# Attention for two heads in plain fp32 instead of split fp32r, with transposes in two row halves and a new order of loads

## The chip, the cores and the metric

The kernel runs on one core of one Trainium2 chip. The metric is device microseconds from one execution of the whole program; the time before is the median of 3 runs, 1116.57 us (1115.66 to 1118.41). One execution was profiled; it took 1115.46 us, and its span from the first to the last instruction is 1113.7 us.

## The reference

Three parts follow one another. Attention with a computed bias, for 4 batches, 8 heads, 576 positions and head size 64:

```python
scores = scale * np.matmul(q, k.transpose(0, 1, 3, 2))
...
scores = scores + bias.transpose(2, 0, 1)[None, :, :, :]
scores = scores - np.max(scores, axis=-1, keepdims=True)
attn = np.exp(scores)
attn = attn / (np.sum(attn, axis=-1, keepdims=True) + 1e-09)
return np.matmul(attn, v).astype(np.float32)
```

The bias comes from a small network of 32 hidden units on the distance of two positions, and does not depend on the batch. Then a bilinear layer on the 2304 tokens, `h = a * b @ w3`, `h @ w_out`, with `a = x @ w1` and `b = x @ w2`. Last a mixture of 8 experts, of which each token uses the one with the largest logit.

## The kernel before

The program is four stages behind one another, each a block that all engines finish before the next begins: the bias is computed and written to memory, attention, the bilinear layer, the experts. Only attention changes its work.

Attention handles 16 pairs of heads (`PAIRS`), two heads of one batch at a time. `c` counts the four groups of two heads, and within a group the four batches follow; a group shares its bias tiles. A pair has 5 steps `qt`, four of 128 query rows and a last one of 64 rows (`ST`). In the last step both heads' 64 rows are stacked into one tile of 128, so each vector operation on it counts once instead of twice.

Products of fp32 numbers are made here from fp32r operands: each number is split into a high part (a rounded copy made by ScalarE, ACT in the profile) and a low part (the difference, by VectorE, DVE). TensorE (PE) multiplies the parts and adds up. For the scores the high and the low part of q are stacked on the 128 partitions (`q2`), so a head of size 64 fills the array, against `k2h` and `k2l`; the values `v2` carry their two parts side by side, and the output's halves are added afterwards (`out`).

The work is software pipelined, in an order written out by hand in each engine's `pair`. In step i:

- PE: `turn(i)` transposes the normalized probabilities of step i (9 transposes, into `psT` and a part of `psO`), some of the steps do a piece of `mix` (probabilities times values, table `MIX`), and `scores(i+3)` comes last. In the steps of `PREP`, q and k of the next pair are transposed in between (`prep`).
- ACT: `hi(i)` copies the transposed probabilities out of PSUM as high parts, then `exp(i+2)` for both heads, and the first half of `out`.
- DVE: `sums` and `invert` of step i+1, `add_bias(i+2)` for both heads (it adds the bias and finds the row's extreme), then `lo(i)`, the low parts.
- GpSimd (POOL): `norm(i+1)` multiplies both heads' exponentials by the inverse sums, and in steps 3 and 4 the low parts of v.
- SyncE (SP): issues all loads in one order, waiting for the buffers with semaphores: `load` (q and k of a pair), `load_values` (v), `next_bias` (the bias tiles of the next group, one query tile at a time).

The buffers `t`, `prob`, `rsum` exist twice (step i uses one, step i+1 the other), `psS` holds the scores of both heads of one step, `psT` one step's transposes.

## Time and profile before

| | |
|---|---|
| median of 3 runs | 1116.57 us |
| profiled execution, its own time | 1115.46 us |
| its span | 1113.7 us |
| mean granted TensorE clock | 0.968 of 2.4 GHz |
| PE busy | 1018.3 us (91%) |
| DVE busy | 591.9 us (53%) |
| ACT busy | 548.1 us (49%) |
| POOL busy | 328.4 us (29%) |
| attention, first transpose to the next stage's first copy | 125.06 to 479.60 us |

The shares are means over four stages with different limits, so the table alone says little on attention. The page's second part cuts the span into 40 slices of 27.8 us, each digit the busy share in tenths:

```profile
PE   3899689999999999889999999999839999999996
...
DVE  7787488998998898863121212121285412531123
ACT  3566388888888888842212121212125523532233
POOL 4000155555555555611111120202141222212121
PEclk7899899999999999999999999999959999999998
```

Attention lies in slices 5 to 17: there PE, DVE and ACT are all at 8 or 9 tenths. Behind it, DVE and ACT are mostly idle and PE is the only busy engine. PEclk is the TensorE clock granted, in tenths of 2.4 GHz.

### The profile page before, as it was taken

How to read it: one execution, taken by the hardware profiler on the slowest of the kernel's cores; microseconds unless marked ns; L12 is line 12 of the kernel's file. 1: busy time of each engine (PE TensorE's matmuls, PEld its weight loads, DVE VectorE, ACT ScalarE, POOL GpSimd, SP SyncE). 2: the span in 40 equal slices, each digit the busy share in tenths (PEclk: the TensorE clock that was granted, in tenths of full speed). 3: DMA queues.
4: the chain of work that ended last, by engine and by line, in shares of the span. 5: the costliest groups of instructions: out<-in, count | busy, mean ns of one | idle time of the engine just before them, and what ended most of it. 6: DMA issues, size and time to landing. Idle time of an engine off the chain costs nothing. (4 is left out here: it accounts for less than half of the span.)

```text
span 1113.7 us, 20156 instructions
## 1 busy us (share of the span) xinstructions
PE 1018.3 (91%) x6053; PEld 858.5 (77%) x6054; DVE 591.9 (53%) x1309; ACT 548.1 (49%) x1141; POOL 328.4 (29%) x377
## 2 busy tenths in 40 slices
PE   3899689999999999889999999999839999999996
PEld 1355578878778888889989898989727887888875
DVE  7787488998998898863121212121285412531123
ACT  3566388888888888842212121212125523532233
POOL 4000155555555555611111120202141222212121
PEclk7899899999999999999999999999959999999998
DMA  7342523532542542140000000013008331641110
GB/s 249 137 170 99 171 65 77 138 95 63 129 108 60 126 117 64 38 116 19 10 20 9 19 9 28 0 60 119 29 11 338 119 116 50 210 152 38 47 35 28
DMA packets 137444, 97.13 MB, mean 87 GB/s; under 512 B 103548, under 2 KB 111868, under 8 KB 137406
## 3 DMA queue, kind: packets, MB, share of 16 engines
q1 hardware_dynamic: 133886, 85.91, 25.9%
q0 software_dynamic: 3520, 10.75, 2.9%
q8 instruction: 19, 0.31, 0.1%
q14 instruction: 19, 0.16, 0.0%
HBM read 76.30 MB, written 21.12 MB: 87 GB/s over the span
## 5 line engine op out<-in xcount | busy, mean ns | idle before, releaser
L489 POOL TENSOR_TENSOR prob<-t,rinv 128x576 f32<-128x576 f32 x144 | 162.7, 1149 | 152.2 <-DVE rinv L626 143.9
L834 POOL TENSOR_TENSOR hlo<-prod,hhi 128x384 fp32r<-128x384 f32 x48 | 49.1, 1024 | 254.0 <-ACT hhi L853 254.0
L520 ACT ACTIVATE t<-t,tmin 128x576 f32<-128x576 f32 x144 | 111.2, 772 | 4.5 <-DVE tmin L597 2.0
L597 DVE CUSTOM_DVE_ANT_0 t<-psS,bias_t 128x576 f32<-128x576 f32 x144 | 107.5, 747 | 8.6 <-issue 4.3
L892 DVE TENSOR_TENSOR prod<-left,psS 128x384 f32<-128x384 f32 x48 | 26.6, 554 | 155.7 <-PE psS L945 155.7
L1305 DVE TENSOR_TENSOR htl<-psT,hth 128x512 fp32r<-128x512 f32 x42 | 28.9, 690 | 145.9 <-ACT hth L1183 145.9
L690 PE MATMUL psS<-k2h,q 128*128 128x288 f32 x320 | 94.4, 314 | 10.3 <-DVE tmin L597 8.2
L527 ACT ACTIVATE pth<-psT 128x512 fp32r<-128x512 f32 (+1 forms) x160 | 85.0, 553 | 22.8 <-PE psT L706 20.8
L608 DVE TENSOR_TENSOR ptl<-psT,pth 128x512 fp32r<-128x512 f32 (+1 forms) x160 | 95.5, 629 | 1.3 <-ACT pth L527 0.6
L706 PE MATMUL psT<-ident,prob 128*128 128x128 f32 (+1 forms) x640 | 82.4, 268 | 10.9 <-POOL prob L489 8.4
L690 PE MATMUL psS<-k2l,q 128*128 128x288 f32 x320 | 88.5, 296 | 0.0
L945 PE MATMUL psS<-xhi,whi 128*128 128x384 f32 x384 | 82.5, 336 | 2.7 <-DVE xhi L879 2.7
L706 PEld LDWEIGHTS psT<-ident,prob 128*128 128x128 f32 (+1 forms) x640 | 63.9, 140 | 25.9 <-issue 25.5
L945 PE MATMUL psS<-xhi,wlo 128*128 128x384 f32 x384 | 82.0, 334 | 0.0
L945 PE MATMUL psS<-xlo,whi 128*128 128x384 f32 x384 | 81.9, 334 | 0.0
L853 ACT ACTIVATE hhi<-prod 128x384 fp32r<-128x384 f32 x48 | 25.2, 526 | 108.2 <-DVE prod L892 108.2
L690 PEld LDWEIGHTS psS<-k2h,q 128*128 128x128 f32 x320 | 60.3, 189 | 18.1 <-DVE tmin L597 14.3
L945 PEld LDWEIGHTS psS<-xhi,whi 128*128 128x128 f32 x384 | 67.6, 188 | 2.9 <-DVE xhi L879 2.9
L945 PEld LDWEIGHTS psS<-xlo,whi 128*128 128x128 f32 x384 | 67.9, 188 | 0.1
L945 PEld LDWEIGHTS psS<-xhi,wlo 128*128 128x128 f32 x384 | 68.0, 188 | 0.0
L185 ACT ACTIVATE hid<-bias_t,b1c 128x576 f32<-128x576 f32 (+17 forms) x72 | 50.1, 747 | 34.8 <-PE psS L278 34.4
L1293 DVE TENSOR_TENSOR ewl<-xT,ewh 128x1024 fp32r<-128x1024 f32 x44 | 51.3, 1220 | 28.4 <-ACT ewh L1168 27.7
(209 smaller groups left out, 2209.9 us busy)
## 6 DMA issues: line engine op xcount, KB each, us to landing
xT<-in_moe_w SPq DMA_DIRECT2D x56, 512.0 KB, 5.9
bias_scratch<-bias_t SPq DMA_DIRECT2D x12, 886.5 KB, 4.2
qraw<-in_q SPq DMA_DIRECT2D x64, 128.0 KB, 2.4
kraw<-in_k SPq DMA_DIRECT2D x64, 128.0 KB, 2.4
bias_t<-bias_scratch SPq DMA_DIRECT2D x16, 288.0 KB, 3.1
x_scratch<-x SPq DMA_DIRECT2D x18, 256.0 KB, 2.0
vraw<-in_v SPq DMA_DIRECT2D x32, 128.0 KB, 2.3
bias_t<-bias_scratch SPq DMA_DIRECT2D x16, 256.0 KB, 3.7
```

What stands on the lines that cost most here:

```text
L185: act.activation(hid[:, m % 2, k, 0:n], dist[:, 0:n], ACT.Relu, bias=b1c[:, 0:1], scale=slope[:, r:r + 1]).then_inc(hid_act, 1)
L489: pool.tensor_tensor(prob[:, w, to, :], t[:, w, e, :], rinv[:, w, e:e + 1].broadcast_to([P, S]), ALU.mult).then_inc(normed, 2 // units(qt))
L520: act.activation(t[:, w, e, :], t[:, w, e, :], ACT.Exp, bias=tmin[:, w, e:e + 1], scale=-1.0, accum_out=rsum[:, w, e:e + 1]).then_inc(expe ...
L527: last = act.activation(pth[:, e, :, qt * P:qt * P + r], psT[:, e, :].rearrange("p (k q) -> p k q", q=P)[:, :, 0:r], ACT.Copy)
L597: dve.tensor_tensor_reduce(out=t[:, w, e, :].rearrange("p (a j) -> p a j", a=2), in0=psS[:, e, :].rearrange("p (a j) -> p a j", a=2)[:, :, ...
L608: last = dve.tensor_tensor(ptl[:, e, :, c], psT[:, e, :].rearrange("p (k q) -> p k q", q=P)[:, :, 0:r], pth[:, e, :, c].bitcast(F32), ALU. ...
L690: last = pe.matmul(psS[:, e, s * 512:s * 512 + HS], q2[:, par, h, c], k[:, par, h, s * HS:(s + 1) * HS], start=(z == 0), stop=(z == len(op ...
L706: last = pe.transpose(psT[:, e, kt * P:kt * P + r], p[rows[e], 1 if tail else e, WHOLE[e] + kt * P:WHOLE[e] + (kt + 1) * P], a.ident[rows[ ...
L834: pool.tensor_tensor(hlo[:, f, :], prod[:, f % 2, :], hhi[:, f, :].bitcast(F32), ALU.subtract).then_inc(h_lo, 1)
L945: last = pe.matmul(o, w[:, i, k, f * P:(f + 1) * P], x[:, k, :], start=(z == 0), stop=(z == len(ops) - 1))
L1293: dve.tensor_tensor(wl[:, k, i, :], wraw[:, i, :], wh[:, k, i, :].bitcast(F32), ALU.subtract).then_inc(w_lo, 1)
L1305: dve.tensor_tensor(htl[:, s * 4:s * 4 + 4, :], psHT[:, s, :].rearrange("p (k n) -> p k n", k=4), hth[:, s * 4:s * 4 + 4, :].bitcast(F32), ...
```

## The change

Attention is written anew with the same pairs, steps and lead times. Scores, transposes and the product with v use plain fp32 operands; high and low parts, and the instructions that make them, are gone (`hi`, `lo`, `split_v`, `pv_lo`, the POOL subtractions). The two heads of a pair are handled side by side in one array: for the scores each head uses 64 rows of the array (`q2[rows]`, `k2[rows]`), for the product with v each head uses 64 columns (`psO[e * D:...]`). Transposes take the upper and the lower 64 query rows apart (`upper_turn`, `lower_turn`), 18 small ones per full step in place of 9, the upper half into the two banks of `psAX`, the lower half into `psB`. ACT then copies out the upper half (`keep`), DVE the lower. q, k and v have two load buffers each (`par`), q and k of a pair take 10 loads where they took 12, and the loads of q, k and v may start a pair earlier; in the groups behind the first, the q and k loads of two pairs are issued ahead of the bias tiles, and the first v loads behind them. The exponentials of step 4 are normalized in three pieces in place of one. `scores` now waits for `add_bias` of both heads before either head starts. `exp`, `add_bias`, the two small instructions of `sums` and the other three stages are as before.

```diff
-def load_qk(sp, a, b, c):
-    for raw, src in ((a.qraw, a.q), (a.kraw, a.k)):
-        for e in range(2):
-            at = e * ST if raw is a.qraw else 0
-            whole = src[b, 2 * c + e, 0:(QT - 1) * P, :].rearrange("(t p) d -> p t d", p=P)
-            tail = src[b, 2 * c + e, (QT - 1) * P:S, :]
-            for w in range(2):
-                sp.dma_start(raw[:, 0:QT - 1, e, w, :], whole).then_inc(a.qk_in, 16)
-            sp.dma_start(raw[at:at + ST, QT - 1, e, :, :], tail.unsqueeze(1).broadcast_to([ST, 2, D])).then_inc(a.qk_in, 16)
+def load_qk(sp, a, b, c, par):
+    for e in range(2):
+        src = a.q[b, 2 * c + e]
+        sp.dma_start(a.qraw[:, par, 0:QT - 1, e, :], src[0:(QT - 1) * P, :].rearrange("(t p) d -> p t d", p=P)).then_inc(a.qk_in[par], 16)
+        sp.dma_start(a.qraw[e * ST:(e + 1) * ST, par, QT - 1, e, :], src[(QT - 1) * P:S, :]).then_inc(a.qk_in[par], 16)
+    src = a.k[b, 2 * c]
+    sp.dma_start(a.kraw[:, par, 0:QT - 1, 0, :], src[0:(QT - 1) * P, :].rearrange("(t p) d -> p t d", p=P)).then_inc(a.qk_in[par], 16)
+    sp.dma_start(a.kraw[0:ST, par, QT - 1, 0, :], src[(QT - 1) * P:S, :]).then_inc(a.qk_in[par], 16)
+    src = a.k[b, 2 * c + 1]
+    sp.dma_start(a.kraw[0:ST, par, 0, 1, :], src[S - ST:S, :]).then_inc(a.qk_in[par], 16)
+    sp.dma_start(a.kraw[ST:P, par, 0, 1, :], src[0:P - ST, :]).then_inc(a.qk_in[par], 16)
+    sp.dma_start(a.kraw[:, par, 1:QT - 1, 1, :], src[P - ST:S - P, :].rearrange("(t p) d -> p t d", p=P)).then_inc(a.qk_in[par], 16)
+    sp.dma_start(a.kraw[0:ST, par, QT - 1, 1, :], src[S - P:S - ST, :]).then_inc(a.qk_in[par], 16)
...
-    q2 = sb("q2", [P, 2, 2, SP_], F32R)
-    k2h, k2l = sb("k2h", [P, 2, 2, S], F32R), sb("k2l", [P, 2, 2, S], F32R)
-    v2 = sb("v2", [P, 2, QT, 2, 2 * D], F32R)
+    q2, k2 = sb("q2", [P, 2, SP_], F32), sb("k2", [P, 2, S], F32)
+    HQ = P // 2
     t = sb("t", [P, 2, 2, S], F32)
     tmin = sb("tmin", [P, 2, 2], F32)
-    prob = sb("prob", [P, 2, 2, S], F32)
-    pth, ptl = sb("pth", [P, 2, QT - 1, S], F32R), sb("ptl", [P, 2, QT - 1, S], F32R)
-    pxh, pxl = sb("pxh", [P, S], F32R), sb("pxl", [P, S], F32R)
+    prob = sb("prob", [P, 2, 2 * S], F32)
+    FULL = 2 * (QT - 1)
+    SLOTS = FULL + 2
+    pt = sb("pt", [P, 2, SLOTS, S], F32)
...
+    psB, psO = a.psTO[:, 0, :], a.psTO[:, 3, :]
+    psAX = a.psTO[:, 1:3, :].rearrange("p b n -> p (b n)")[:, 0:SLOTS * HQ]
+    psA, psX = psAX[:, 0:FULL * HQ], psAX[:, FULL * HQ:SLOTS * HQ]
...
-    MIX = {0: (-1, 1, 0), 1: (-1, 1, 1), 3: (0, 0, 0), 4: (0, 0, 1)}
-    PREP = {0: (0, 1), 1: (2, 3)}
-    FIRST = [psS[:, 0, :], psS[:, 1, :], psT[:, :, :].rearrange("p b n -> p (b n)"), a.psO[:, :, :].rearrange("p b n -> p (b n)")]
-    def bank(e, final):
-        return psS[:, e, :] if final else psO
+    upper_x, mixed, o_ev = sem("upper_x"), sem("mixed"), sem("o_ev")
+    MIX = {0: (1, 1, (0,)), 1: (1, 1, (1, 2)), 2: (1, 1, (3, 4)), 3: (0, 0, (0, 1, 2)), 4: (0, 0, (3, 4))}
+    DONE = {2: (1, 1), 4: (0, 0)}
...
                 n = c * B + b
-                sp.wait_ge(prep_tr, n * 4)
-                load_qk(sp, a, b, c)
+                if not (isinstance(n, int) and n < 2):
+                    sp.wait_ge(prep_tr, n * 2 - 2)
+                load_qk(sp, a, b, c, b % 2)
...
             with sp.Fori(1, H // 2) as c:
                 load(0, c)
+                load(1, c)
+                for qt in range(QT):
+                    if qt == 2:
+                        load(2, c)
+                    next_bias(c, qt)
                 load_values(0, c)
-                for qt in range(2):
-                    next_bias(c, qt)
-                load(1, c)
-                for qt in range(2, QT):
-                    next_bias(c, qt)
-                load_values(1, c)
-                for b in range(2, B):
-                    load(b, c)
+                load(3, c)
+                for b in range(1, B):
                     load_values(b, c)
...
+                if qt < QT - 1:
+                    for e in range(2):
+                        pool.tensor_tensor(prob[:, w, e * S:(e + 1) * S], t[:, w, e, :], rinv[:, w, e:e + 1].broadcast_to([P, S]), ALU.mult).then_inc(normed, 1)
+                    return
+                pool.tensor_tensor(prob[0:ST, w, 0:S], t[0:ST, w, 0, :], rinv[0:ST, w, 0:1].broadcast_to([ST, S]), ALU.mult).then_inc(normed, 1)
+                pool.wait_ge(normed, n * NORMS + 2 * qt + 1)
+                pool.tensor_tensor(prob[ST:P, w, 0:S - ST], t[ST:P, w, 0, ST:S], rinv[ST:P, w, 0:1].broadcast_to([ST, S - ST]), ALU.mult).then_inc(normed, 1)
+                pool.tensor_tensor(prob[ST:P, w, S:S + ST], t[ST:P, w, 0, 0:ST], rinv[ST:P, w, 0:1].broadcast_to([ST, ST]), ALU.mult).then_inc(normed, 1)
...
+            def prep_q(n, par):
+                act.wait_ge(prep_tr, n * 2 + 1)
+                act.activation(q2[:, par, :].rearrange("p (t h i) -> p h t i", h=2, i=HQ),
+                               psS[:, 0, :].rearrange("p (h z) -> p h z", h=2)[:, :, 0:QT * HQ].rearrange("p h (t i) -> p h t i", i=HQ),
+                               ACT.Copy, scale=-SCALE).then_inc(q_ok, 1)
...
+            def keep(n, par, qt):
+                act.wait_ge(turned, n * 2 * QT + 2 * qt + 2)
+                if qt < QT - 1:
+                    act.activation(pt[:, par, :, qt * P:qt * P + HQ], psAX.rearrange("p (k q) -> p k q", q=HQ), ACT.Copy).then_inc(ptA_ok, 1)
+                else:
+                    act.activation(pt[:, par, 0:QT - 1, qt * P:S], psA[:, 0:(QT - 1) * HQ].rearrange("p (k q) -> p k q", q=HQ), ACT.Copy).then_inc(ptA_ok, 1)
...
+            def out(n, grp):
                 c0, c1 = GROUPS[grp]
-                act.wait_ge(mixed, n * 4 + grp * 2 + e + 1)
-                if final:
-                    act.wait_ge(o_ev, n * 4 + grp * 2 + e)
-                act.activation(pv_lo[:, 0:c1 - c0], bank(e, final)[D:P, 0:c1 - c0], ACT.Copy).then_inc(o_lo, 1)
-            def split_v(n, par):
-                act.wait_ge(v_in, (n + 1) * 64)
-                for rows, tiles, heads in VPARTS:
-                    act.activation(v2[rows, par, tiles, heads, 0:D], vraw[rows, tiles, heads, :], ACT.Copy).then_inc(v_hi, 1)
+                act.wait_ge(mixed, n * 2 + grp + 1)
+                hold(act, a.passed)
+                act.activation(xT[:, ds(n * S + c0, c1 - c0)], psO[:, 0:c1 - c0], ACT.Copy).then_inc(o_ev, 1)
...
+            def prep_k(n, par):
+                dve.wait_ge(prep_tr, n * 2 + 2)
+                dve.tensor_copy(k2[:, par, 0:S - ST].rearrange("p (t h i) -> p h t i", h=2, i=HQ),
+                                psS[:, 1, :].rearrange("p (h z) -> p h z", h=2)[:, :, 0:(QT - 1) * HQ].rearrange("p h (t i) -> p h t i", i=HQ))
+                dve.tensor_copy(k2[:, par, S - ST:S], psS[:, 1, (QT - 1) * HQ:QT * HQ]).then_inc(k_ok, 1)
...
+            def keep(n, par, qt):
+                if qt < QT - 1:
+                    dve.wait_ge(turned, n * 2 * QT + 2 * qt + 1)
+                    dve.tensor_copy(pt[:, par, 0:FULL, qt * P + HQ:(qt + 1) * P], psB.rearrange("p (k q) -> p k q", q=HQ)).then_inc(ptB_ok, 1)
                 else:
-                    rows = slice(0, P) if qt < QT - 1 else slice(ST, P)
-                    dve.tensor_tensor(pxl[rows, c], psX[rows, 0:r], pxh[rows, c].bitcast(F32), ALU.subtract).then_inc(lo_ok, 1)
+                    dve.wait_ge(turned, n * 2 * QT + 2 * qt + 2)
+                    dve.tensor_copy(pt[:, par, QT - 1:FULL, qt * P:S], psB[:, 0:(QT - 1) * HQ].rearrange("p (k q) -> p k q", q=HQ))
+                    dve.tensor_copy(pt[0:ST, par, FULL, qt * P:S], psX[0:ST, 0:HQ])
+                    dve.tensor_copy(pt[ST:P, par, FULL, qt * P:S], psX[ST:P, HQ:P]).then_inc(ptB_ok, 1)
...
+                raw = (qraw, kraw)[j]
                 for tt in range(QT):
-                    r = rows_of(tt) if j % 2 else P
-                    last = pe.transpose(buf[:, tt * P:tt * P + r], raw[0:r, tt, e, :, :].rearrange("p w d -> p (w d)"), a.ident[0:r, 0:r])
+                    for h in range(2 if tt < QT - 1 or j == 0 else 1):
+                        rows = slice(h * HQ, (h + 1) * HQ)
+                        last = pe.transpose(psS[:, j, h * 512 + tt * HQ:h * 512 + (tt + 1) * HQ], raw[rows, par, tt, :, :].rearrange("p e d -> p (e d)"), a.ident[rows, rows])
...
-                ops = [(h, k) for h in ((e,) if units(qt) == 2 else (0, 1)) for k in (k2h, k2l)]
                 for s in range(2):
-                    for z, (h, k) in enumerate(ops):
-                        last = pe.matmul(psS[:, e, s * 512:s * 512 + HS], q2[:, par, h, c], k[:, par, h, s * HS:(s + 1) * HS],
-                                         start=(z == 0), stop=(z == len(ops) - 1))
-                last.then_inc(scored, 2 // units(qt))
+                    for e in range(2):
+                        rows = slice(e * D, (e + 1) * D)
+                        last = pe.matmul(psS[:, e, s * 512:s * 512 + HS], q2[rows, par, c], k2[rows, par, s * HS:(s + 1) * HS], start=True, stop=True)
+                        if s == 1:
+                            last.then_inc(scored, 1)
...
+                def upper_turn(z, at):
+                    return pe.transpose(psAX[:, z * HQ:(z + 1) * HQ], p[upper, at:at + P], a.ident[upper, upper])
+                def lower_turn(z, at):
+                    return pe.transpose(psB[:, z * HQ:(z + 1) * HQ], p[lower, at:at + P], a.ident[lower, lower])
+                def lower_last():
+                    pe.wait_ge(upper_x, step + 1)
                     hold(pe, a.passed)
+                    return pe.transpose(psX[:, HQ:P], p[lower, S - ST:S + ST], a.ident[lower, lower])
...
+                for kt in range(QT - 1):
+                    upper_turn(kt, kt * P)
+                    lower_turn(kt, kt * P)
+                pe.wait_ge(normed, norms(n, qt, 1))
+                hold(pe, a.passed)
+                upper_turn(FULL, S - ST).then_inc(upper_x, 1)
+                for kt in range(QT - 1):
+                    last = lower_turn(QT - 1 + kt, S + ST + kt * P)
+                    upper_turn(QT - 1 + kt, S + ST + kt * P)
+                last.then_inc(turned, 1)
+                lower_last().then_inc(turned, 1)
...
+                    pe.wait_ge(v_in[par], (n // 2 + 1) * 16 * V_LOADS)
+                    if not (isinstance(n, int) and n == 0 and grp == 0):
+                        pe.wait_ge(o_ev, n * 2 + grp)
+                for kt in tiles:
+                    if kt < QT - 1:
+                        for e in range(2):
+                            pe.matmul(psO[e * D:(e + 1) * D, 0:c1 - c0], vraw[:, par, kt, e, :], pt[:, par, e * (QT - 1) + kt, c0:c1], start=(kt == 0), stop=False)
+                        continue
+                    whole = (c1 - c0) // P * P
+                    for e in range(2):
+                        last = pe.matmul(psO[e * D:(e + 1) * D, 0:whole].rearrange("d (t h i) -> d t h i", h=2, i=HQ), vraw[:, par, kt, e, :],
+                                         pt[:, par, FULL:SLOTS, c0:c0 + whole].rearrange("p h (t z) -> p t h z", z=P)[:, :, :, 0:HQ], start=False, stop=(c1 < S))
+                    if c1 == S:
+                        for e in range(2):
+                            last = pe.matmul(psO[e * D:(e + 1) * D, whole:c1 - c0], vraw[:, par, kt, e, :], pt[:, par, FULL, c0 + whole:c1], start=False, stop=True)
...
+                        if qt == 0 and not last:
+                            pe.wait_ge(q_ok, n + 2)
+                            pe.wait_ge(k_ok, n + 2)
+                        else:
+                            for e in range(2):
+                                pe.wait_ge(biased, (n * QT + qt + 2) * 2 + e + 1)
+                        scores(*later(n, par, qt, 3))
...
```

On PE, at the first step of a pair in the loop, from the transposes of q to the first transposes of the next step (`psS<-ident,qraw` is the transposing of q, `psS<-k2h,q` a score product, `prob` the probabilities). Before:

```order
L679 MATMUL psS<-ident,qraw 128x128 x5
L740 REGISTER_ALU
L679 MATMUL psS<-ident,kraw 128x128 x4
L679 MATMUL psS<-ident,kraw 128x64
L723 ISA
L727 MATMUL psO<-pth,v 128x320 x4
L727 MATMUL psO<-pxh,v 128x320
L727 MATMUL psO<-ptl,v 128x320 x4
L727 MATMUL psO<-pxl,v 128x320
L747 ISA
L690 MATMUL psS<-k2h,q 128x288
L690 MATMUL psS<-k2l,q 128x288
```

After the change:

```order
L606 MATMUL psS<-ident,qraw 128x64 x10
L696 REGISTER_ALU
L606 MATMUL psS<-ident,kraw 128x64 x9
L671 ISA
L673 ISA
L677 MATMUL psTO<-pt,vraw 64x320 x2
L703 REGISTER_ALU
L620 MATMUL psS<-k,q 128x288 x4
L642 REGISTER_ALU
L631 MATMUL psTO<-ident,prob 128x64
```

All of q and k is now transposed in this step (before, the second head followed a step later), only one tile of the product with v stands behind it, and the scores are four products of 288 columns for both heads.

On DVE, in a step without transposing of q and k (`t,tmin<-psS,bias_t` is `add_bias`, `ptl` and `pxl` are the low parts, `pt` the probabilities). Before:

```order
L621 TENSOR_SCALAR rinv<-rsum 128x2
L626 RECIPROCAL rinv<-rinv 128x2
L597 ISA t,tmin<-psS,bias_t 128x576
L597 ISA tmin 128x1
L608 TENSOR_TENSOR ptl<-psT,pth 128x4x128 x2
L615 TENSOR_TENSOR pxl<-psO,pxh 128x128
```

After the change, in the first step of a pair:

```order
L578 RECIPROCAL rinv<-rinv 128x2
L555 ISA t,tmin<-psS,bias_t 128x576
L555 ISA tmin 128x1
L555 ISA t,tmin<-psS,bias_t 128x576
L555 ISA tmin 128x1
L565 COPY pt<-psTO 128x8x64
L541 COPY k<-psS 128x2x4x64
L543 COPY k<-psS 128x64
```

One copy stands where two subtractions and a small one stood, and the copy of k comes behind it.

On SP, in the loop over the groups. Before, the values of the group's first pair were loaded ahead of its bias tiles:

```order
L437 REGISTER_ALU
L357 DMA vraw<-in_v 128x4x64
L358 DMA vraw<-in_v 64x64
L357 DMA vraw<-in_v 128x4x64
L358 DMA vraw<-in_v 64x64
L441 ISA
L350 ISA
L350 DMA bias_t<-bias_scratch 128x576
```

After the change, they come behind the last bias tile, and the loads of q of the group's last pair behind them:

```order
L351 DMA bias_t<-bias_scratch 64x64
L351 ISA
L351 DMA bias_t<-bias_scratch 64x512
L358 DMA vraw<-in_v 128x4x64
L359 DMA vraw<-in_v 64x64
L358 DMA vraw<-in_v 128x4x64
L359 DMA vraw<-in_v 64x64
L426 ISA
L329 ISA
L329 DMA qraw<-in_q 128x4x64
```

## Rows read from the trace of the kernel before

**Rows 1.** Busy time of each engine over one pair of heads.
```profile
core 0: us, PE busy (x) PEld busy (x) DVE busy (x) ACT busy (x) POOL busy (x), PEclk, DMA share, GB/s
311.27:332.72 21.45, 19.99 (x148) 17.30 (x147) 19.35 (x54) 18.41 (x47) 12.00 (x12) 1.00 0.33 75
```

**Rows 2.** Timeline of PE: start, duration, instructions, idle time before.
```profile
303.64 0.72 PE L727 MATMUL psO<-pth,v 128*128 128x256 f32 x4
...
304.89 0.30 PE L690 MATMUL psS<-k2h,q 128*128 128x288 f32 x1
...
310.56 0.63 PE L706 MATMUL psT<-ident,prob 128*128 128x128 f32 x4 [0.52 <-POOL prob L489]
...
311.27 0.74 PE L679 MATMUL psS<-ident,qraw 128*128 128x128 f32 x5
...
332.72 0.74 PE L679 MATMUL psS<-ident,qraw 128*128 128x128 f32 x5
```

**Rows 3.** Timeline of PE: the ten transposes of a 64-row step.
```profile
306.04 0.52 PE L706 MATMUL psT<-ident,prob 64*128 64x64 f32 x7
306.34 0.22 PE L708 MATMUL psT<-ident,prob 64*64 64x64 f32 x1
...
306.46 0.22 PE L714 MATMUL psO<-ident,prob 64*128 64x64 f32 x1
```

**Rows 4.** Timeline of PE in the bias stage: plain fp32 in four column quarters.
```profile
64.38 0.72 PE L278 MATMUL psS<-hid,w2n 128*32 128x304 f32 x8
65.03 1.20 PE L303 MATMUL psO<-wout_hi,w3t_lo 128*128 128x512 f32 x4
...
99.17 1.06 PE L278 MATMUL psS<-hid,w2n 128*32 128x512 f32 x8
100.16 1.66 PE L303 MATMUL psO<-wout_lo,w3t_hi 128*128 128x512 f32 x6
```

**Rows 5.** Groups of instructions by line and shape: count, busy us, mean ns.
```profile
L509 ACT ACTIVATE q<-psS 128x640 fp32r<-128x640 f32 x31 | 21.8, 705 | 19.0 <-PE psS L679 18.7
L527 ACT ACTIVATE pth<-psT 128x256 fp32r<-128x256 f32 x32 | 12.1, 378 | 0.4
L903 DVE COPY x<-psO 128x512 f32<-128x512 f32 x18 | 12.4, 692 | 75.9 <-PE psO L957 75.9
L608 DVE TENSOR_TENSOR ptl<-psT,pth 128x256 fp32r<-128x256 f32 x32 | 13.2, 413 | 0.1
L584 DVE TENSOR_TENSOR k2l<-psS,k2h 128x64 fp32r<-128x64 f32 x15 | 3.2, 214 | 0.0
```

**Rows 6.** Timeline of DVE, ACT and POOL.
```profile
299.92 0.17 DVE L621 TENSOR_SCALAR rinv<-rsum 128x2 f32<-128x2 f32 x1 [0.80 <-ACT t L520]
300.40 0.76 DVE L597 CUSTOM_DVE_ANT_0 t<-psS,bias_t 128x576 f32<-128x576 f32 x1
...
304.60 0.78 ACT L520 ACTIVATE t<-t,tmin 128x576 f32<-128x576 f32 x1
...
305.29 0.19 ACT L520 ACTIVATION_READ_ACCUMULATOR t<-t,tmin 128x1 f32 x1
...
308.02 2.25 POOL L489 TENSOR_TENSOR prob<-t,rinv 128x576 f32<-128x576 f32 x2 [1.29 <-DVE rinv L626]
```

**Rows 7.** Timeline of SP's issues of loads.
```profile
246.48 0.38 SPq L357 DMA_DIRECT2D vraw<-in_v  x1
...
248.18 0.49 SPq L358 DMA_DIRECT2D vraw<-in_v  x1
...
305.00 5.25 SPq L350 DMA_DIRECT2D bias_t<-bias_scratch  x9
```

**Rows 8.** Issues of bias tiles during attention: count, size, us to landing.
```profile
bias_t<-bias_scratch SPq DMA_DIRECT2D x14, 256.0 KB, 3.7
```

**Rows 9.** Timeline of PE: first transposes and first scores of attention.
```profile
125.06 1.30 PE L679 MATMUL psS<-ident,qraw 128*128 128x128 f32 x5 [5.19 <-PEq L131]
...
129.84 0.61 PE L690 MATMUL psS<-k2h,q 128*128 128x288 f32 x1
```

285 lines of the change are left out of this document (91 added, 194 removed).

## Prediction

> **What bounds the kernel now.** I read the page's slices first: attention is the one stage the change touches, and there PE, DVE and ACT all stand at 8 to 9 tenths. So I took the time of one pair of heads. The same transposes of q start at 311.27 and at 332.72 [rows 2], 21.45 us apart, and in that stretch PE is busy 19.99, DVE 19.35, ACT 18.41 and POOL 12.00 us at full clock [rows 1]. Three engines share the bound: to win, all three must lose work, and the chain of waits that links them must get shorter. The third view is the timeline, for single durations and for the gaps between engines.
>
> **Costs of the new PE work.** The scores before were 8 fp32r products of 288 columns a step, from 304.89 [rows 2] to the next transposes at 306.04 [rows 3], 1.15 us. Plain fp32 doesn't occur in attention except as transposes, but in the bias stage it does, four matmuls in the four column quarters of the array: 304 columns take 0.65 us (64.38 to 65.03) and 512 take 0.99 (99.17 to 100.16) [rows 4]. That is 0.34 us for 208 columns, 1.64 ns a column (four cycles at 2.4 GHz), plus 0.15 us per visit, and the four quarters cost this once, so they run side by side. Two column halves (the product with v) should do so as well: 1.64 ns times 256 + 320 columns times 5 tiles is 4.7 us a pair. It is 9.4 if they run one after the other. Before, one head's product on 256 columns took 1.25 us (303.64 to 304.89) [rows 2].
>
> Row halves side by side are seen only in the transposes of the 64-row step. The program has four of L706, then L708, then four more of L706, but seven L706 start before L708 [rows 3]: the second head, in the lower rows, runs beside the first. Ten take 0.42 us from first to last start, and 0.22 more to end. Part of this is a late start of the second half; I take 0.04 us each, between 0.03 and 0.05. So 18 transposes cost 0.72 + 0.22, 0.95 us with rounding up. Scores of a full step, two heads in two row halves, 2 times 288 columns: 0.94 us if side by side, 1.88 if not. I take 0.94.
>
> A pair then costs PE: 101 transposes at 0.04, 4.0; scores 5 x 0.94 = 4.7; product with v 4.7; and a fixed 0.15 us each time PE goes from row halves to column halves or back (11 times, 1.65). Sum 15.1.
>
> The 0.15 us is what the Trainium skill says too: "TensorEngine Tiling (Array Packing)", section Key Properties, says that a change of tiling mode drains TensorE. It speaks against this change, since attention now alternates every step; without it the sum would be 13.4, with it 15.1.
>
> "TensorE: Matmul & The Clock Gate", Part 3, of the Trainium skill gives a measured 3.07 times for four row tiles, not 4. By that share a pair of halves would gain 1.5 instead of 2 and the scores and products with v would cost 3.1 us more a pair; rows 4 show no such loss for columns, and no row tells of fp32 scores.
>
> **The other engines, per pair.** DVE: `sums` plus the gap to the next instruction 0.48 (299.92 to 300.40), `add_bias` 0.76 and its read-out 0.8 together [rows 6]; a copy of 512 from PSUM 0.69, of 256 about 0.41, of 64 about 0.21 [rows 5]. So 5 x 0.48 + 9 x 0.8 + 4 x 0.69 + (0.41 + 2 x 0.21) + (0.69 + 0.21 for k) = 14.1 us, from 19.35. ACT: the exponentials 0.88 each (304.60 to the end of 305.29's read-out) [rows 6], nine are 7.9; four copies of 640 elements at 0.705 and one of 256 at 0.38, q 0.705 [rows 5], two outputs of about 0.4: 12.6, from 18.41. POOL: a full step is 2.25 [rows 6], four are 9.0; step 4 in three pieces, 576, 512 and 64 wide. The first should cost half of 2.25, the others by their widths, 2.5 in all with the waits between. Sum 11.5. No engine is above 15.1.
>
> **The chain that sets the period.** Through the double buffers, step i hands to step i+2. Transposes of i end; ACT copies the upper half (0.705) and does both exponentials (1.76); DVE does `sums` (0.48) and `add_bias(i+3)` for both heads (1.6), which PE now awaits whole; then scores (0.94) and the transposes of i+2 (0.95). With five handovers of 0.05 us the hop is 6.7 us. The handover from POOL is longer: it ends at 310.27 [rows 6] and PE starts at 310.56 [rows 2], 0.29. Beside the hop lies the way over POOL: sums 0.38 and 0.1, 2.25, 0.29 and the second half of the transposes 0.62, which is 6.2 with ACT's part. Over two pairs the chain visits each step once:
> 0 to 2: 6.7, plus q's copy between the exponentials 0.7, plus two mode changes 0.3 (step 4's scores use the whole array): 7.7.
> 1 to 3: `add_bias` once instead of twice; the way over POOL decides: 6.2.
> 2 to 4: one exponential, three short normalizations: 5.6.
> 3 to 0: 6.7.
> 4 to 1: a short copy (minus 0.3), but k of the next pair: `keep` 0.69, the copies of k 0.9, before the scores: 8.0.
> Sum 34.2, so 17.1 us a pair. That is above every engine's sum, so waits are the new bound, with PE 2 us below it.
>
> **Loads.** SP takes 2.19 us for the four loads of v (246.48 to the end of 248.18's), 0.55 each, and 5.25 for nine of bias, 0.58 each [rows 7]. A pair needs 14 loads, 7.9 us, and a quarter of 15 bias loads: 10 us of 17, enough on average. At a change of group it bunches up. SP waits for the last product of two pairs before, then issues v (2.2), q and k twice (10 x 0.58 = 5.8 each), bias 0 and 1 (1.75 each), q and k again (5.8), bias 2 (1.75): 24.9 us, and landing 3.7 from the last issue [rows 8], 28. `add_bias` wants this tile seven steps of 3.4 us and some 1.8 us within a step later, 25.8 us. That is 2.2 us of stall at each of 3 changes of group, 7 us in all. It is 0 if a load's issue takes 0.5 us and 13 if it takes 0.65. Before, this queue had 21.45 us a pair and I count no stall.
>
> **Start.** Before, 20 transposes of 128 columns stand ahead of the first scores, 4.78 us (125.06 to 129.84) [rows 9], where the page's clock row has 8 tenths. After, 19 of 64 columns in two halves, about 1.2, and a copy of k of 0.9. I take 2 us saved, 0 to 3.
>
> **Sum.** 16 x (21.45 - 17.1) = 69.6, plus 2, minus 7: 64.6 us off the profiled execution's 1115.46 gives 1051. Its span is 1113.7, 1.8 less, and the median of the runs 1.1 above it, within their own spread, so I forecast 1051.
>
> **The rivals.**
> Row halves take turns in fp32 scores. For it: no row shows fp32 products in row halves, only transposes. Against: transposes overlap [rows 3]. PE's sum rises by 4 x 0.94 to 18.9 and the chain by about 1.9; PE decides, 19.3 a pair: 16 x 2.15 = 34, with start and loads 1086.
> No halves overlap at all, and the kernel is slower: the product with v costs 9.4, PE's sum is 15.1 + 3.8 + 4.7 = 23.6 us. It decides as soon as the sum is over 21.45, that is from 6.4 us of lost overlap a pair; 16 x 2.2 = 35 more and 5 for loads: 1155. Against it are rows 3 and 4, both.
> The chain is shorter than I add it up, because handovers overlap and transposes of q and k hide under others' work. Then PE's 15.1 decides, 15.3 a pair: 98 saved, 1020 with some stall of loads.
> The forecast's own ends: with 0.05 us a transpose (0.2 a hop) and handovers of 0.1 instead of 0.05 (0.25 a hop), two and a half hops a pair cost 1.1 more, 18.2 a pair; with 13 us of stall 1075. With 0.03 and no cost of handovers it is 16.0, and 1025 without stall. Both ends at once are unlikely on either side.
>
> **Numbers.** Forecast (chain of about 17 us a pair) 0.78, its own range 1030 to 1072; serial row halves 0.08; engine bound 0.08; no overlap at all 0.04; anything else 0.02, half of it slower. About 0.3% (3 us) is what a measurement of this kernel can tell from no change. The three first cases are all faster: 0.94; slower 0.05; the same 0.01. The range 1028 to 1078 leaves out both cases of serial halves and most of the engine-bound one.
>
> **What would show it.** A pair takes 16.5 to 17.8 us from one transposing of q to the next. The four score matmuls of a step start in twos, and take 0.95 us to the next transposes; if 1.9, the first rival. The product with v takes 0.42 or 0.52 us a tile. PE is busy below nine tenths in attention, waiting mostly for `add_bias`. DVE waits for a bias load once or twice in each later group. ACT's copy of 640 takes 0.7. The prediction is wrong if the period is under 16 or over 18.5, or if another stage than attention moves by over 3 us.

## The result: 1078 us, faster by 3.5%, and 27 us above the forecast

The changed kernel takes 1078.28 us (median of 4 runs, 1074.81 to 1079.1), the kernel before 1116.12 beside it (4 runs). The ratio is 0.9654, 95% interval 0.9626 to 0.9681. The forecast was 1051 with a range of 1028 to 1078. So the sign was right, the measured median lies 0.3 us beyond the range's upper end, and 37.8 of the 65 us came.

The profiled execution has a span of 1076.9 us (before 1113.7). These are the parts of its page that answer to those shown of before: busy times, then tenths in 40 slices of 26.9 us.

```profile
PE 967.8 (90%) x6613; PEld 765.7 (71%) x6614; DVE 475.9 (44%) x1053; ACT 436.2 (41%) x821; POOL 319.1 (30%) x361
...
PE   2899688889798899899999999999559999999996
...
DVE  7788265666566567451212121211574513521123
ACT  3566155556556466331212121211314524522333
POOL 5000065556556566220212111111412122221121
PEclk7899889999989899999999999999779999999998
```

In attention (slices 5 to 17, the last in part) DVE and ACT fell from 8 or 9 tenths to mostly 5 or 6. PE stands between 7 and 9 behind the first of these slices. What before did not have is a granted clock (PEclk) under 9 tenths in the middle of attention, in slices 12 and 14.

All of the difference is in attention. The timeline shows the next stage's first copies (start, length). The first row is of the kernel after, the second of e1, a kernel of the experiments below:

```profile
442.36 1.15 ACT L798 ACTIVATE whi<-qraw 128x512 fp32r<-128x512 f32 x2 [0.29 <-PEq L420]
```

```profile
418.66 1.15 ACT L811 ACTIVATE whi<-qraw 128x512 fp32r<-128x512 f32 x2 [0.28 <-PEq L420]
```

Before it was 479.60. From there to the end of the span it is 634.1 us before, 634.5 after and 634.4 in e1. Attention ends 37.2 us earlier, the span is 36.8 shorter: nothing is won behind it. In e1 attention ends 23.7 us earlier still.

**One pair.** The time from one pair's transposes of q to the next's is uneven now, which it was not before. In order it is 13.5, 18.5, 19.8, 21.0, 20.6, 18.8, 17.3, 19.1, 20.9, 18.5, 18.8, 19.2, 21.1, 18.8 and 17.4 us. Busy time of the engines in three of these, with the granted clock in the third column from the end:

```profile
core 0: us, PE busy (x) PEld busy (x) DVE busy (x) ACT busy (x) POOL busy (x), PEclk, DMA share, GB/s
...
177.10:198.10 21.00, 17.25 (x187) 11.85 (x184) 12.12 (x37) 11.48 (x26) 11.43 (x11) 0.92 0.22 50
237.50:254.90 17.40, 16.10 (x189) 11.07 (x187) 12.17 (x38) 11.21 (x27) 11.30 (x12) 1.00 0.08 17
313.50:332.30 18.80, 17.49 (x188) 12.12 (x185) 12.11 (x38) 11.15 (x27) 11.23 (x12) 0.91 0.07 16
```

The middle one is an undisturbed pair: 17.4 us (forecast: 17.1), where [rows 1] have 21.45, DVE at 12.2 from 19.35, ACT at 11.2 from 18.41. The last one waits for no load, but has a stretch at 1.2 GHz (0.91 of full speed on average), and takes 1.4 us more. The first has both. Its wait stands in the timeline, where PE stood idle for 3.15 us until `load`'s last transfer of k had landed. The scores behind it, already in the next pair, ran at 1.2 GHz again, 2.29 us for the eight records instead of 1.24:

```profile
188.14 0.52 SPq L359 DMA_DIRECT2D vraw<-in_v  x1
...
195.56 0.47 SPq L338 DMA_DIRECT2D kraw<-in_k  x1
...
197.88 0.52 PE L606 MATMUL psS<-ident,qraw 64*128 64x64 f32 x10 [3.15 <-DMA kraw<-in_k]
...
199.68 2.29 PE L620 MATMUL psS<-k,q 64*128 64x288 f32 x8 [0.32 <-DVE k L543]
```

The table of waits from 120 to 450 us (us in total, times, longest) has two waits for a DMA, and the same table of before has none:

```profile
PE psS L606 <- DMA kraw<-in_k: 10.7, 4, 3.1
...
DVE t L555 <- DMA bias_t<-bias_scratch: 5.7, 2, 2.9
```

There is a third wait for a bias tile, at the first change of group:

```profile
217.59 0.76 DVE L555 CUSTOM_DVE_ANT_0 t<-psS,bias_t 128x576 f32<-128x576 f32 x1 [2.48 <-POOL prob L471]
```

The profile puts it down to POOL. But the tile's last load landed at 217.23 us, 0.36 us ahead of this start, and in the two waits of the table it is 0.36 us as well (293.42 to 293.78, 371.00 to 371.36). So DVE waited for bias tiles for 8.2 us in all. PE in turn stood idle behind these three waits for 2.8, 3.2 and 3.2 us, up to 218.50, 294.69 and 372.27.

### The profile page after: what moved, and what is told of

Its sections match the earlier page's. It is cut to its first block and busy times, and to the rows that moved or that the text cites. A ratio compares the mean times of both kernels' runs of the same rounds, so it can differ in the third digit from the quotient of the medians.

```text
span 1076.9 us, 20024 instructions
## 1 busy us (share of the span) xinstructions
PE 967.8 (90%) x6613; PEld 765.7 (71%) x6614; DVE 475.9 (44%) x1053; ACT 436.2 (41%) x821; POOL 319.1 (30%) x361
## 5 line engine op out<-in xcount | busy, mean ns | idle before, releaser
L471 POOL TENSOR_TENSOR prob<-t,rinv 128x576 f32<-128x576 f32 x128 | 144.0, 1146 | 222.0 <-DVE rinv L578 222.0
L555 DVE CUSTOM_DVE_ANT_0 t<-psS,bias_t 128x576 f32<-128x576 f32 x144 | 104.0, 756 | 60.7 <-PE psS L620 44.2
L620 PE MATMUL psS<-k,q 64*128 64x288 f32 x512 | 91.3, 480 | 14.1 <-DVE tmin L555 8.9
L1262 DVE TENSOR_TENSOR htl<-psTO,hth 128x512 fp32r<-128x512 f32 x42 | 29.0, 691 | 145.7 <-ACT hth L1140 145.6
L620 PEld LDWEIGHTS psS<-k,q 64*128 64x128 f32 x512 | 51.3, 210 | 46.6 <-DVE tmin L555 20.7
L677 PE MATMUL psTO<-pt,vraw 128*64 128x320 f32 (+1 forms) x512 | 81.9, 432 | 1.1 <-ACT xT L516 0.7
L507 ACT ACTIVATE pt<-psTO 128x640 f32<-128x640 f32 x64 | 45.1, 705 | 89.9 <-PE psTO L640 89.9
L631 PEld LDWEIGHTS psTO<-ident,prob 64*128 64x128 f32 x656 | 55.3, 147 | 18.1 <-issue 9.6
L631 PE MATMUL psTO<-ident,prob 64*128 64x64 f32 x656 | 57.8, 232 | 0.9 <-POOL prob L477 0.8
L914 PE MATMUL psTO<-w3o_hi,hhi 128*128 128x512 f32 x144 | 57.2, 397 | 0.0
```

Of the source, the lines that this page charges most:

```text
L471: pool.tensor_tensor(prob[:, w, e * S:(e + 1) * S], t[:, w, e, :], rinv[:, w, e:e + 1].broadcast_to([P, S]), ALU.mult).then_inc(normed, 1)
L555: dve.tensor_tensor_reduce(out=t[:, w, e, :].rearrange("p (a j) -> p a j", a=2), in0=psS[:, e, :].rearrange("p (a j) -> p a j", a=2)[:, :, ...
L620: last = pe.matmul(psS[:, e, s * 512:s * 512 + HS], q2[rows, par, c], k2[rows, par, s * HS:(s + 1) * HS], start=True, stop=True)
L631: return pe.transpose(psAX[:, z * HQ:(z + 1) * HQ], p[upper, at:at + P], a.ident[upper, upper])
L677: pe.matmul(psO[e * D:(e + 1) * D, 0:c1 - c0], vraw[:, par, kt, e, :], pt[:, par, e * (QT - 1) + kt, c0:c1], start=(kt == 0), stop=False)
L914: last = pe.matmul(psX[:, s % 2, :], h[:, f, c], w[:, f, :], start=(z == 0), stop=(z == len(ops) - 1))
```

## Experiments

Each of these ran with the kernel before on the same chip (1117.8 to 1118.1 us there). The kernel after was not measured again on these chips; where it ran, before took 1116.1, so distances to it are uncertain by some 2 us. e1 to e3 change the kernel after; e5 to e10 change e1. There is no e4.

**e1: the loads of q and k a pair earlier.** SP works its queue in order: in the lines above, the issues of k end at 196 us, behind those of v, which end at 188.7. In the kernel after, `load_values` of a pair, which waits until the product with v of two pairs earlier is done, stands ahead of the next pair's `load`, whose buffers have long been free. e1 issues `load` first, in the first group too, and its last group has nothing more to load:

```diff
-            for b in range(1, B):
-                load(b, 0)
-                load_values(b, 0)
-            with sp.Fori(1, H // 2) as c:
-                load(0, c)
-                load(1, c)
+            load(1, 0)
+            load_values(1, 0)
+            load(2, 0)
+            load(3, 0)
+            load(0, 1)
+            load_values(2, 0)
+            load(1, 1)
+            load_values(3, 0)
+            def group(c, more):
...
                 load_values(0, c)
                 load(3, c)
-                for b in range(1, B):
-                    load_values(b, c)
+                load_values(1, c)
+                if more:
+                    load(0, c + 1)
+                load_values(2, c)
+                if more:
+                    load(1, c + 1)
+                load_values(3, c)
```

`more` is false in the last group. Both loaders also get an increment of a counter that nothing waits for, behind their wait.

> The changed kernel with the loads of q and k issued one pair earlier, ahead of the values and ahead of the bias tiles; nothing else differs. Theory A: of the 27 us by which the changed kernel missed the forecast, the waits for k (10.7 us) and bias tiles (5.7 us) are the root, and the eight stretches at 1.2 GHz in attention follow from the idle time they cause. Then every pair takes the 17.4 us of the undisturbed ones, no stretch at 1.2 GHz is left between 160 and 420 us, and the kernel takes 1050 to 1057 us. Theory B: the clock falls by itself, because TensorE waits in every step of the chain; then only the waits for loads go, and it takes 1064 to 1070. Theory C, loads don't matter: over 1074.

Measured: 1054.92 us (1053.79 to 1055.81), ratio 0.9435, interval 0.9414 to 0.9455, 23.4 us under the kernel after. No wait for a DMA is left in attention. The pairs take 17.4 to 17.6 us but for the first (13.6), the second (18.5) and one with a slow stretch:

```profile
208.60:226.10 17.50, 16.04 (x181) 11.01 (x181) 12.09 (x38) 11.53 (x27) 11.59 (x12) 1.00 0.23 51
261.00:279.80 18.80, 17.51 (x181) 12.01 (x181) 12.10 (x38) 11.14 (x27) 11.23 (x12) 0.91 0.54 141
```

The kernel after has eight such stretches in attention, not counting the low clock of its first two pairs; e1 has one, with no wait of PE over 0.8 us in the 20 us ahead of it. So the order of the loads was worth 23 us, by the waits and by the clock that fell behind them.

**e2: ACT's copy behind the first exponential.** Does ACT's copy of 640 elements (0.705 us) sit on the chain that sets the pair?

```diff
-                    keep(n, par, qt)
                     if qt < QT - 2 or not last:
                         exp(*later(n, par, qt, 2), 0)
+                    keep(n, par, qt)
```

> The changed kernel with ACT's order within a step altered: the first head's exponential of step i+2 stands ahead of the copy of the probabilities of step i instead of behind it. No engine's work changes. Theory A (a chain of waits through ACT, DVE and PE sets the 17.4 us of a pair): the chain loses one exponential, 0.88 us a step; a pair without a stall falls to 15.3 to 16.2 us. The loads then come later for it, so of the 20 us won some goes into more stall: 1058 to 1070 us. Rival (TensorE's own work, about 15.9 us busy of 17.4, is the bound already, and its gaps are unavoidable): a pair stays at 17.1 to 17.5, 1076 to 1080 us.

Measured: 1083.98 us (1081.03 to 1087.02), ratio 0.9686, interval 0.9661 to 0.9711; an undisturbed pair takes 17.7 instead of 17.4. My theory missed, and so did the rival (1076 to 1080). The timeline shows why, here in a step with two exponentials: ACT is now idle ahead of the first, for want of DVE's bias addition, and the copy stands between the two.

```profile
245.61 0.78 ACT L500 ACTIVATE t<-t,tmin 128x576 f32<-128x576 f32 x1 [1.76 <-DVE tmin L555]
...
246.39 0.68 ACT L507 ACTIVATE pt<-psTO 128x640 f32<-128x640 f32 x1
...
246.97 0.76 ACT L500 ACTIVATE t<-t,tmin 128x576 f32<-128x576 f32 x1
```

Ahead of the exponential ACT had time for most of the copy in the old order: in the kernel after, a copy runs from 241.40 to 242.10 us, and what the exponential needs of DVE is there at 241.71, so it costs 0.3 to 0.4 us and not 0.7. Behind it the copy delays the second exponential, and with it the sums. So where an engine waits for a late input, what stands ahead of the wait is nearly free; I had read the copy's length as its price.

**e3 and e5: the transposes of a full step as nine of 128 rows.** This takes back the row halves in the transposes of the full steps alone, once with the loads of after (e3) and once with those of e1 (e5). The two copies and the product with v read the tiles in the matching order, at the same sizes.

```diff
                 for kt in range(QT - 1):
-                    upper_turn(kt, kt * P)
-                    lower_turn(kt, kt * P)
+                    last = pe.transpose(psB[:, kt * P:(kt + 1) * P], p[:, kt * P:(kt + 1) * P], a.ident[:, :])
+                last.then_inc(turned, 1)
                 pe.wait_ge(normed, norms(n, qt, 1))
                 hold(pe, a.passed)
-                upper_turn(FULL, S - ST).then_inc(upper_x, 1)
                 for kt in range(QT - 1):
-                    last = lower_turn(QT - 1 + kt, S + ST + kt * P)
-                    upper_turn(QT - 1 + kt, S + ST + kt * P)
-                last.then_inc(turned, 1)
-                lower_last().then_inc(turned, 1)
+                    pe.transpose(psAX[:, kt * P:(kt + 1) * P], p[:, S + ST + kt * P:S + ST + (kt + 1) * P], a.ident[:, :])
+                pe.transpose(psAX[:, (QT - 1) * P:QT * P], p[:, S - ST:S + ST], a.ident[:, :]).then_inc(turned, 1)
```

> The changed kernel with the transposes of the four full steps made as nine of 128 rows again (head 0 into the one bank, head 1 and the last key tile into the other two); DVE copies head 0, ACT head 1, the same sizes as before; step 4 is unchanged. It undoes the row halves alone. Theory A (transposes are on the chain): nine at 0.109 us take 0.98 us where eighteen in two halves take 0.54; PE also changes its tiling once more a step, 0.15 us. DVE may copy head 0 sooner, which is not on the chain. A pair without a stall takes 18.5 to 19.5 us instead of 17.4, and the kernel 1086 to 1105 us, less some of it where a load was awaited. Rival (the transposes hide under POOL's normalization): 1074 to 1080.

Measured: 1085.29 us (1082.18 to 1086.39), ratio 0.971, interval 0.9689 to 0.973, just under the theory's range; the undisturbed pair takes 18.3 us, not 18.5 or more.

> The kernel of e1 (loads of q and k issued a pair earlier) with the transposes of the four full steps undone to nine of 128 rows each, as in e3. Theory (the row halves shorten every pair, and the load stalls hid part of it): the unstalled pair goes from 17.4 to about 18.3 us, as e3's unstalled pair did, and 16 pairs bring 15 us: 1066 to 1073. Rival (e3's longer pair came from its stalls and the halves are worth nothing in themselves): 1053 to 1058. Rival (the halves are worth only what e3 measured in all, 7 us): 1060 to 1063.

Measured: 1069.24 us (1067.65 to 1069.36), ratio 0.9561, interval 0.9544 to 0.9578. An undisturbed pair of e3, and one of e5:

```profile
236.80:255.10 18.30, 17.46 (x145) 11.59 (x146) 12.14 (x38) 11.18 (x27) 11.28 (x12) 1.00 0.07 16
```

```profile
248.70:267.20 18.50, 17.47 (x147) 11.59 (x147) 12.13 (x38) 11.58 (x27) 11.65 (x13) 1.00 0.41 99
```

PE's busy time rises by 1.4 us and the pair by 0.9 to 1.0. In e5 this gives 14.3 us over e1, as 16 pairs should; in the profiled executions 12.6 of it lie in attention. In e3 only 7.0 over the kernel after: its longer pairs give the queue of loads more time (the waits for k are 6.5 us in all instead of 10.7), and its profiled execution has three slow stretches (one of double length) instead of eight. A late queue takes away gains made elsewhere.

**e6 and e7: the way over the sums made shorter and longer.** The chain of the prediction passes DVE's `sums` two and a half times a pair. e6 leaves the addition of 1e-9 out (each sum is at least 1, so no bit changes), e7 has a second addition of zero:

```diff
-                dve.tensor_scalar(rinv[...], rsum[...], EPS, None, ALU.add).then_inc(eps_ok, 1)
-                dve.wait_ge(eps_ok, step + 1)
-                dve.reciprocal(rinv[...], rinv[...]).then_inc(inv_ok, 1)
+                dve.reciprocal(rinv[...], rsum[...]).then_inc(inv_ok, 1)
```

> The kernel of e1 without VectorE's addition of 1e-9 to the sums of exponentials (each sum is at least 1, so it changes no bit): the reciprocal reads the sums directly. In e1 the addition starts 0.18 to 0.20 us ahead of the reciprocal. Theory (the two-step chain scores, bias, exponential, sums, normalising, transposes sets the pair, and passes the addition 2.5 times in a pair): 0.19 x 2.5 x 16 = 7.6 us less, 1045 to 1049. Rival (a one-step loop over the exponentials, the sums and the next bias addition sets it): 0.19 x 5 x 16 = 15 us less, 1038 to 1042. Rival (an engine's busy time, TensorE's 16.1 us of 17.4, sets the pair): no change, 1053 to 1057.

Measured: 1051.47 us (1049.48 to 1054.1), ratio 0.9408, interval 0.9385 to 0.9432: 3.5 us under e1, less than any chain would give and more than none. The pairs take 17.3 to 17.4, and none has a slow stretch.

> The kernel of e1 with a second addition (of zero) on VectorE between the first and the reciprocal: 0.19 us more in the same place. Two-step chain: 7.6 us more, 1060 to 1065. One-step loop: 15 us more, 1067 to 1072. An engine sets the pair: 1053 to 1057, since VectorE is busy for 12.2 us of 17.4 only.

Measured: 1063.32 us (1059.07 to 1064.08), ratio 0.9515, interval 0.9499 to 0.9531: 8.4 us above e1, by the medians what the two-step chain says. Undisturbed pairs take 17.6 to 17.8. A pair of e6 and one of e7:

```profile
295.20:312.50 17.30, 16.04 (x181) 11.01 (x181) 11.24 (x33) 11.31 (x27) 11.41 (x12) 1.00 0.23 51
```

```profile
335.90:353.50 17.60, 16.04 (x181) 11.01 (x181) 12.98 (x45) 11.34 (x27) 11.30 (x12) 1.00 0.55 146
```

The pairs do not bear the 8.4 out. The profiled execution of e7 is the fastest of its four, 1059.07 us at a granted clock of 0.965; the other three took 1062.92 to 1064.08 at 0.957 to 0.959. In the profiled executions the 13 pairs from the third on take 225.5 us in e6, 228.3 in e1 and 231.1 in e7, with no, one and one slow stretch. Without the stretches e7's pair is 0.2 us longer than e1's and e6's 0.1 shorter, where two and a half passages of 0.19 us are 0.48 either way. So `sums` lies on what sets the pair, but not with the weight that the two-step chain gives it, and shortening it meets something else at about 17.3. What made the other executions of e7 slower still is not shown; their lower clock says that slow stretches had a part.

The next candidate is PE, busy for 16.0 us with 1.3 of waits that are not all in the chain; that it is PE was not tried by itself. e6 is also the fastest kernel of this study, faster than both.

**e8 and e9: do the row halves of the scores run side by side?** e8 issues the four score products head by head, e9 puts both heads into the upper 64 rows (its second head's scores are then the first head's).

```diff
-                for s in range(2):
-                    for e in range(2):
+                for e in range(2):
+                    for s in range(2):
```

```diff
-                        rows = slice(e * D, (e + 1) * D)
+                        rows = slice(0, D)
```

> The kernel of e1 with the four score products of a full step issued head by head, so that neighbours use the same 64 rows, instead of alternating between the row halves. The work is the same. Theory (neighbours in different row halves run at the same time, neighbours in the same half one after the other): the eight records take 1.9 to 2.0 us instead of 0.95, TensorE's 16.1 us of a pair become 19.9 us, and the pair follows it: 16 x 2.5 = 40 us more, 1085 to 1100. Rival (TensorE has slack: the first head's scores are then ready as early as before, and the second's hide behind the first's bias addition): 1055 to 1062. Rival (the halves do not overlap and the eight records are short anyway): 1053 to 1057.

Measured: 1056.25 us (1053.86 to 1057.62), ratio 0.9442, interval 0.9423 to 0.9461, the same as e1 within their spread. The theory of this run, that neighbours in one half take turns, missed. The scores take no longer either: from the first record to the first transpose behind it 1.07 us in the timeline.

```profile
275.08 1.25 PE L633 MATMUL psS<-k,q 64*128 64x288 f32 x8
276.15 0.22 PE L644 MATMUL psTO<-ident,prob 64*128 64x64 f32 x1
```

That could mean that the halves never mattered. e9 tells:

> The kernel of e1 with both heads' score products of a full step in the upper 64 rows of the array (the second head's scores are then computed from the first head's q and k, so the output is not the reference's; shapes and number of instructions are the same). In e8 the order of issue made no difference, and its records still start in twos. Theory (the row halves run side by side whatever the order of issue, and this is worth 0.95 us a step): the eight records take about 1.9 us instead of 0.95, TensorE's 16.1 us a pair become 19.9, and a pair takes 19.5 to 20.5 us instead of 17.4: 1085 to 1105, which also prices the rival of serial row halves of the prediction. Rival (a product with 64 rows is short by itself, so the halves gain nothing from each other): 1053 to 1057.

Measured: 1119.3 us (1114.01 to 1120.96, 10 runs), ratio 1.0001, interval 0.9985 to 1.0017. The pair, 20.3 to 20.4 us, came as the theory has it, and the time lies above its 1085 to 1105, for reasons below. The score records take 1.8 us from first to last start. In between, at 346.30, a transpose of the lower rows (L647) already runs, which is issued behind all of them:

```profile
344.74 1.96 PE L633 MATMUL psS<-k,q 64*128 64x288 f32 x7
346.30 0.27 PE L647 MATMUL psTO<-ident,prob 64*128 64x64 f32 x1
346.54 0.40 PE L633 MATMUL psS<-k,q 64*128 64x288 f32 x1
```

An undisturbed pair of e9, and the next stage's first copy:

```profile
310.50:330.90 20.40, 19.82 (x182) 13.80 (x181) 12.16 (x38) 11.24 (x27) 11.47 (x12) 1.00 0.19 43
```

```profile
470.48 1.15 ACT L811 ACTIVATE whi<-qraw 128x512 fp32r<-128x512 f32 x2 [0.28 <-PEq L420]
```

PE is busy for 19.8 us of a pair of 20.4 and bounds it nearly alone. So the row halves do overlap, and e8's order of issue does not matter: the second head's records start beside the first head's although four records of the first are issued ahead of them. The traces of e8 have single records starting in twos, 0.013 to 0.045 us apart, with 0.243 us from most twos to the next.

Not all of the 64.4 us between e9 and e1 is the scores. Attention ends at 470.48 us instead of 418.66, 51.8 us later, and that is what serial scores cost here: 38 us for the 13 pairs from the third on (e1's slow stretch left out), 11.5 in the first two, where the clock also stays at 1.2 GHz for 37.6 us instead of 20.5, and 3.7 in the last, less 1.3 for that stretch. The other 12.6 us lie behind attention (647.0 us against 634.4): with wrong scores the tokens go to other experts, and the experts work on 22 blocks of tokens instead of 21 (176 transposes of `ehid` instead of 168). The whole change, with e1's loads, makes attention 60.9 us shorter than before, so most of that gain, though not all, rests on the overlap of the scores.

**e10: a pause of DVE, with no load in it.** After's slow stretches came with its waits for loads. Is it the idle PE or the loads?

```diff
+                    if qt == 1:
+                        for i in range(6):
+                            dve.memset(idle[:, i, :], 0.0)
                     if more:
                         sums(*later(n, par, qt, 1))
```

> The kernel of e1 with six fills of a spare tile (576 columns each) on VectorE at the second step of every pair, ahead of the sums: a pause without any load in it. An estimate from a copy of 512 elements at 0.69 us: 0.6 to 0.75 us each, 3.6 to 4.5 us a pair, of which 0.5 to 1 hides in VectorE's own idle time. Theory (TensorE's clock falls to 1.2 GHz after it stood idle for about 3 us, whoever caused it, and each such stretch costs about 1.4 us): the pairs show eight or more stretches at 1.2 GHz, and the time is 16 x (2.6 to 4) + (8 to 15) x 1.4 above e1: 1108 to 1140. Rival (the clock in the changed kernel fell because of the loads or their DMA traffic): one or two stretches as in e1, 16 x (2.6 to 4) above e1: 1096 to 1119. The traces' count of stretches decides between the two, since the times overlap.

Measured: 1100.0 us (1098.77 to 1105.07), ratio 0.9849, interval 0.9818 to 0.988. A fill took 0.54 us, less than I had estimated, and the time lies below the theory's range and in the rival's; the count of stretches was to decide. PE now waits 2.3 us for DVE in each pair, and from the fifth pair on every second pair has a stretch at 1.2 GHz. Two neighbours, and the wait between them in PE's timeline:

```profile
240.10:261.20 21.10, 17.50 (x181) 11.83 (x181) 15.32 (x46) 11.30 (x27) 11.27 (x12) 0.92 0.19 42
...
261.20:281.00 19.80, 16.11 (x181) 11.02 (x181) 15.14 (x44) 11.62 (x27) 11.56 (x12) 1.00 0.37 89
```

```profile
244.28 1.30 PE L694 MATMUL psTO<-pt,vraw 128*64 128x320 f32 x8
247.84 2.29 PE L631 MATMUL psS<-k,q 128*128 128x288 f32 x4 [2.26 <-DVE tmin L569]
```

There are seven such stretches and one more in the second pair, each within 1.5 us of the end of a wait of 2.1 to 2.9 us, and no wait for a load. e1 with the same loads has one. A pair with one takes 1.2 to 1.3 us more, PE's busy time 1.4 more. A wait for a load is not needed for it; a PE that stands idle for DVE is enough. In the same trace eight pairs have the same wait and full clock, so a wait of this length makes a slow stretch likely, not certain.

## Why the prediction was right and where it missed, step by step

- **Row halves and column halves side by side** (scores 0.94 us, transposes 0.04 each, product with v 0.42 or 0.52 a tile). Right. In an undisturbed pair of after:

```profile
256.81 1.24 PE L620 MATMUL psS<-k,q 64*128 64x288 f32 x8 [0.32 <-DVE k L543]
257.86 0.22 PE L631 MATMUL psTO<-ident,prob 64*128 64x64 f32 x1
...
261.88 0.76 PE L677 MATMUL psTO<-pt,vraw 128*64 128x320 f32 x4
262.47 0.60 PE L681 MATMUL psTO<-pt,vraw 128*64 128x256 f32 x4
262.91 0.28 PE L685 MATMUL psTO<-pt,vraw 128*64 128x64 f32 x4
263.12 1.24 PE L620 MATMUL psS<-k,q 64*128 64x288 f32 x8
```

  Scores to transposes 1.05 us. In the product with v a tile of 320 columns takes 0.59 us, and the last key tile's 320, done as 256 and 64, 0.44 and 0.21. The steps' 18 transposes take 0.8 us from 257.86 to 258.65. The rival of serial halves was rightly rejected, but its price was too small: 19.3 us a pair and 1086 in all, where e9's serial scores gave 20.4 and 1119, or some 1107 without what the experts took longer. I had summed PE's 18.9, and e9 shows 19.8; the 0.9 is the same gap as between my 15.1 and the 16.1 of the undisturbed pair, so PE's sum was 1 us too low throughout. In the undisturbed pair the scores take 5.4 us with their changes of mode, as summed. The product with v takes 5.75 instead of 5.45, and the transposes make up the rest.
- **The other engines.** DVE 14.1, ACT 12.6, POOL 11.5 predicted; 12.2, 11.2 and 11.3 measured. My sums for DVE and ACT are 1.9 and 1.4 too high. Of DVE's, 0.7 is gaps that I counted beside the `sums`, and most of the rest that an instruction starts up to 0.08 us before its neighbour ends, so nine bias additions keep DVE busy for 6.6 us instead of 7.2. In ACT the nine exponentials take 7.0 us of busy time instead of 7.9. None of the three bounds, so it cost nothing.
- **The chain, 17.1 us a pair.** 17.4 measured, inside the 16.5 to 17.8 named. The number is better than its mechanism. `sums` does lie on what sets the pair, but 0.19 us more or less in each step moved the pair by 0.2 and 0.1 us where the chain has 0.48; e6 also shows that a shorter chain soon meets something else, close to 17.3, which the rival "15.3 a pair" overlooked. So that 17.1 came this near is in part luck. From the third pair on a pair without a slow stretch gains 4.07 us over before instead of 4.35, over 13 pairs 3.6 us.
- **Loads, 7 us of stall.** This step failed: the sum put the loads of q and k at nothing. The bias tiles came about as reckoned: one wait at each of the three changes of group, 2.5, 2.9 and 2.8 us on DVE, 8.2 in all. But I looked at the queue only at the change of group and only for the bias, with q and k taken as always early because a pair needs 10 us of issue out of 17. That mean is right and says nothing on order. `load_values` waits for the product two pairs back and holds the `load` behind it, so k comes 2.3 to 3.1 us late for the last pair of the first group and for the first of each later group, 10.7 us in all. Of e1's 23.7 us earlier end some 9 are the clock (below), so the stalls were about 14 to 15 us, twice the 7. (PE's seven waits behind late loads are 19.8 us, of which 4 or so stand at the same places in undisturbed pairs.)
- **The clock.** The prediction did not consider it: it took the full clock of [rows 1] for every later pair too. Eight stretches at 1.2 GHz in attention against one in e1, at 1.3 to 1.4 us each, are 9 to 10 us more. The forecast itself had waits of 2.2 us in it, and the price of such a wait is not its length alone: in the kernel after PE stands idle for 2.3 to 3.2 us seven times behind late loads, and a slow stretch begins within 2.1 us of the end of each. The eighth stretch, at 315.4 us, has no wait of PE over 0.8 us in the 20 us ahead of it; why it is there stays open. "TensorE: Matmul & The Clock Gate" of the Trainium skill, section "HAM oscillation", tells of a kernel in which the wait for a DMA throttles TensorE again and again. The seven waits agree, and e10 shows that the wait need not be one for a DMA.
- **Start, 2 us saved, and 16 pairs.** This failed too. I took 4.35 us for each of 16 pairs and 2 on top. The first pair does not run in the steady order: it took 13.9 us before and 13.5 after, at 1.2 GHz throughout (0.50 of full speed in its window, 0.75 before), so 0.4 came instead of 6.35. What the shorter transposes saved went at least in part into slower scores: three sets at 2.29 us instead of 1.24. The second pair runs at 0.84 of full speed and takes 18.5.
- **Other stages unmoved.** Right: 634.1 and 634.5 us behind attention.

Together, for attention's end (forecast 415.0, measured 442.4): stalls 14 to 15 instead of 7, about 7.5 us; the clock, with the one stretch that e1 keeps, 10 to 11; the first two pairs, less what the last pair gained, some 6; the pair at 17.4 to 17.5 instead of 17.1, 3.6. That is 27 to 28 for 27.4. The working of the kernel was understood and its interruptions were not.

## What to carry to other kernels

A queue that is long enough on average can still be late in its order: write down for each transfer when its buffer comes free, when it is wanted, and which wait stands ahead of it on the same queue. When a change makes a stage faster, that list has to be made for the new pace, and each stall on TensorE priced twice, once as time and once as the lower clock that may follow. Multiply a saving per iteration only by the iterations that run in the steady order, not by the first and last. And where a kernel computes something wrong for a test, compare the stage that was changed and not the whole: later stages may depend on the values, as the experts did in e9.
